# Moving the rectified copy of the first products from VectorE to ScalarE in a top-1 expert layer

## The chip, the cores and the metric

The kernel runs on one core of a Trainium2 chip. The metric is the device time of one execution in microseconds; lower is better. Runs of the kernel before gave 573.87, 574.97 and 576.40 us (median 574.97).

## The reference, cut to what matters

The reference has three parts in a row: a windowed attention with block summaries, a layer with one expert per token, and a dense layer with the Mish function. The change lies in the second part:

```
logits = x @ w_gate + modality_bias[modality_id]      # 1536 tokens, 8 experts
e_idx = argmax(logits); gate_w = softmax(logits)[e_idx]
for e in range(8):
    mask = e_idx == e
    h = maximum(x[mask] @ w1[e], 0)                   # 512 -> 1024
    out[mask] = gate_w[mask] * (h @ w2[e])            # 1024 -> 512
```

How the tokens spread over the experts depends on the inputs. With those used here, three experts get tokens.

## The kernel before, in words

Attention works through 12 tiles of 128 tokens. Then the tokens are sorted by expert and cut into slots of 128 rows, each slot with one expert. Slot 0 is peeled and runs with plain fp32; twelve more slots follow in loops over j. An outer loop over r goes through the experts in use ("runs"). Then stage two, the dense layer, goes through 3 blocks of 512 tokens with 16 steps each.

Products are made of split operands: each fp32 operand has a high half (rounded) and a low half (the rest), and a product is three matmuls, high x high, high x low and low x high. ScalarE makes high halves by a cast (`split_piece`, L1145, for weights; `keep_slot`, L1149, `keep_hidden`, L1201, `keep_yT`, L1197, for rows); VectorE then makes low halves by a subtraction (`low_piece`, L1364; `low_slot`, L1592; `low_hidden`, L1659; `low_yT`, L1666). The weights of an expert come in 8 pieces of 512 KB: pieces 0 to 3 are w1, pieces 4 to 7 are w2. SP loads a piece of the next expert (L385) when VectorE has made the low half of the present one.

All order is written out by hand: each engine has its own list of instructions, and counting semaphores join them. For one slot j TensorE does (`expert_slot`, L942):

- the first products, in two halves n = 0, 1 of 512 columns, 12 matmuls each, into banks 0 and 1 (L955); each half raises `h_psum`
- `turn_hidden(j, 0)`: four transposes of h_slot's first half (L649, waits for `h_made`), `turn_y(j)`, the output of the slot before, `turn_slot(j + 1)`, the next slot's rows, and `turn_hidden(j, 1)`
- the output products, 24 matmuls (L975); the first of each half of 12 wait for `hT_hi`, the ninth for `hT_lo`, the fifth for the low half of the weights.

VectorE's list for a slot (L1669) begins with `activate(j, 0)` and `activate(j, 1)`, which take the maximum of a bank and 0 into h_slot (L1655). Then come `low_hidden(j, 0)`, `low_yT(j)`, `low_hidden(j, 1)`, `low_slot(j + 1)`. ScalarE's list (L1203) is `keep_y(j)` (L1192, the scaled output of the slot before), `keep_hidden(j, 0)`, `keep_yT(j)`, `keep_hidden(j, 1)`, `keep_slot(j + 1)`. Ahead of the first slot of a run, ScalarE has `split_piece` for pieces 4 to 7 and VectorE `low_piece` for the same; behind its last slot both have pieces 0 to 3 of the next run. In the peeled slot 0, ScalarE already takes the rectified copies (`first_activate`, L1157).

Of the kernel before, what the change touches and what calls it, by code (L numbers as in the profile page):

```python
# [14 lines left out]
ALU = mybir.AluOpType  # L15
# [24 lines left out]
def bass_block_summary_attention__top1_moe__mish_mlp_kernel(  # L40
# [55 lines left out]
    with ExitStack() as ctx:  # L96
        def sb(name, shape, dt=F32, c=ctx):
            return c.enter_context(nc.sbuf_tensor(name, shape, dt))

        def sem(name):  # L100
            return ctx.enter_context(nc.semaphore(name))

        bank = ctx.enter_context(nc.psum_tensor("bank", [P, 8, 512], F32))
# [135 lines left out]
        h_slot = sb("h_slot", [P, F], F32, slot_bufs)  # L239
# [28 lines left out]
        s = {n: sem(n) for n in names}  # L268
# [786 lines left out]
        def _(act):  # L1055
# [85 lines left out]
            def split_piece(r, p, wait=None):  # L1141
                act.wait_ge(s[f"raw_loaded{p}"], 16 * (r + 1))
                if wait is not None:
                    act.wait_ge(*wait)
                a.copy(e_split[:, p // 4, 0, p % 4 * PIECE:(p % 4 + 1) * PIECE], e_raw[:, p, :]).then_inc(s["e_hi"], 1)  # L1145

            def keep_slot(j, at=5):
                act.wait_ge(s["xTs_psum"], j + 1)
                a.copy(xT_slot[:, 0], bank[:, at, :].rearrange("p (c n) -> p c n", n=P)).then_inc(s["xTs_hi"], 1)  # L1149
# [2 lines left out]
                act.wait_ge(s["xTs_psum"], 1)  # L1152
                a.copy(xT_first[:, :, :], bank[:, 7, :].rearrange("p (c n) -> p c n", n=P)).then_inc(s["xTs_hi"], 1)

            def first_activate(n):
                act.wait_ge(s["h_psum"], n + 1)
                a.activation(h_slot[:, n * 512:(n + 1) * 512], bank[:, n, :], ACT.Relu).then_inc(s["h_made"], 1)  # L1157

            def first_hidden(n):
# [11 lines left out]
            split_piece(0, 2)  # L1171
            split_piece(0, 3)
            split_piece(0, 4)
            first_activate(0)

            act.wait_ge(s["dve_step"], GATE_STEP)
            a.activation(g_exp[:, 1], g_exp[:, 0], ACT.Exp).then_inc(s["gate_exp"], 1)
            split_piece(0, 5)
            first_hidden(0)
            split_piece(0, 6)  # L1180
            first_activate(1)
            split_piece(0, 7)
            first_hidden(1)

# [4 lines left out]
            def keep_y(j):  # L1189

                act.wait_ge(s["y_psum"], j)
                a.activation(y_slot[:, :], bank[:, 4, :], ACT.Copy, scale=gate_slot[:, bass.ds(j, 1)]).then_inc(s["y_made"], 1)  # L1192

            def keep_yT(j):
                p0 = act.value_load(table[0:1, T_START, bass.ds(j, 1)], min_val=0, max_val=N)
                act.wait_ge(s["yT_psum"], j)
                a.copy(yT[:, 0, :, bass.ds(p0, P)], bank[:, 6, :].rearrange("p (c n) -> p c n", n=P)).then_inc(s["yT_hi"], 1)  # L1197

            def keep_hidden(j, n):
                act.wait_ge(s["hT_psum"], 2 * j + n + 1)  # L1200
                a.copy(hT_slot[:, 0, 4 * n:4 * n + 4, :], bank[:, 2 + n, :].rearrange("p (c n) -> p c n", n=P)).then_inc(s["hT_hi"], 1)  # L1201

            def expert_slot(j):  # L1203
                keep_y(j)
                keep_hidden(j, 0)
                keep_yT(j)
                keep_hidden(j, 1)
                keep_slot(j + 1)
# [6 lines left out]
            with act.Fori(1, end) as j:  # L1215
                expert_slot(j)
# [4 lines left out]
            with act.Fori(1, runs) as r:  # L1221
                start = act.value_load(table[0:1, T_FIRST, bass.ds(r, 1)], min_val=2, max_val=SLOTS)
                end = act.value_load(table[0:1, T_FIRST, bass.ds(r + 1, 1)], min_val=3, max_val=SLOTS)
                for p in range(4, PIECES):

                    split_piece(r, p, (s["y_psum"], start) if p == 4 else None)
                with act.Fori(start, end) as j:
                    expert_slot(j)
                for p in range(4):

                    split_piece(r + 1, p, (s["h_psum"], 2 * end) if p == 0 else None)
# [60 lines left out]
        def _(dve):  # L1292
            d = nc.vector
# [296 lines left out]
            def low_slot(j):  # L1590
                dve.wait_ge(s["xTs_hi"], j + 1)
                d.tensor_tensor(xT_slot[:, 1], bank[:, 5, :].rearrange("p (c n) -> p c n", n=P),  # L1592
                                xT_slot[:, 0].bitcast(F32), ALU.subtract).then_inc(s["xTs_lo"], 1)
# [56 lines left out]
            end = dve.value_load(first_end[0:1, 0:1], min_val=2, max_val=SLOTS)  # L1650
            dve.wait_ge(s["starts_made"], 1)

            def activate(j, n):
                dve.wait_ge(s["h_psum"], 2 * j + n + 1)
                d.tensor_scalar(h_slot[:, n * 512:(n + 1) * 512], bank[:, n, :], 0.0, None, ALU.max).then_inc(s["h_made"], 1)  # L1655

            def low_hidden(j, n):
                dve.wait_ge(s["hT_hi"], 2 * j + n + 1)
                d.tensor_tensor(hT_slot[:, 1, 4 * n:4 * n + 4, :], bank[:, 2 + n, :].rearrange("p (c n) -> p c n", n=P),  # L1659
                                hT_slot[:, 0, 4 * n:4 * n + 4, :].bitcast(F32), ALU.subtract).then_inc(s["hT_lo"], 1)  # L1660

            def low_yT(j):

                p0 = dve.value_load(table[0:1, T_START, bass.ds(j, 1)], min_val=0, max_val=N)
                dve.wait_ge(s["yT_hi"], j)
                d.tensor_tensor(yT[:, 1, :, bass.ds(p0, P)], bank[:, 6, :].rearrange("p (c n) -> p c n", n=P),  # L1666
                                yT[:, 0, :, bass.ds(p0, P)].bitcast(F32), ALU.subtract).then_inc(s["yT_lo"], 1)

            def expert_slot(j):  # L1669
                activate(j, 0)  # L1670
                activate(j, 1)
                low_hidden(j, 0)
                low_yT(j)
                low_hidden(j, 1)
                low_slot(j + 1)

            with dve.Fori(1, end) as j:
                expert_slot(j)
# [4 lines left out]
            with dve.Fori(1, runs) as r:  # L1683
                start = dve.value_load(table[0:1, T_FIRST, bass.ds(r, 1)], min_val=2, max_val=SLOTS)
                end = dve.value_load(table[0:1, T_FIRST, bass.ds(r + 1, 1)], min_val=3, max_val=SLOTS)
                for p in range(4, PIECES):
                    low_piece(r, p)
                with dve.Fori(start, end) as j:
                    expert_slot(j)
                for p in range(4):  # L1690
                    low_piece(r + 1, p)
# [107 lines left out]
```

## Time and profile before

| | |
|---|---|
| Median of 3 runs | 574.97 us |
| Profiled execution, its time | 576.3 us |
| Profiled execution, its span | 574.5 us |
| TensorE matmuls | busy 544.2 us, 95% of the span |
| TensorE weight loads | 438.8 us, 76% |
| VectorE | 409.7 us, 71%, 917 instructions |
| ScalarE | 287.8 us, 50%, 570 instructions |
| GpSimd | 67.2 us, 12% |

Busy shares are averages over stages with different limits. Matmuls overlap, so that their rows, added up, are longer than the time that they fill. In timelines the first column is the start and the second the length, in us; a row with "x24" merges 24 instructions, and what stands in brackets is the idle time of the engine ahead of it and what ended that. "PEld" is TensorE's weight load, "DVE" VectorE, "ACT" ScalarE. The trace has slots 1 to 12 from 140.9 to 296.0 us.

### The profile page before, as it was taken

What the parts mean: (1) busy time and instruction counts of PE and PEld (TensorE: products, weight loads), DVE (VectorE), ACT (ScalarE), POOL (GpSimd) and SP (SyncE); (2) the same over time, 40 slices, a digit from 0 to 9 for tenths busy, and PEclk for the clock granted to TensorE, in tenths of its full rate; (3) what the DMA queues carried; (4) which work ended last, traced back from release to release, by engine and by line L of the source; (5) the groups of instructions that cost most, each with busy time, mean ns of one, the idle gap of its engine ahead of it and who ended that gap; (6) DMA issues with size and microseconds to landing.
All of it is one profiled execution on the core that took longest, in us unless ns stands there. A gap on an engine that the chain in (4) does not pass through costs nothing.

```text
span 574.5 us, 9148 instructions
## 1 busy us (share of the span) xinstructions
PE 544.2 (95%) x2950; PEld 438.8 (76%) x2951; DVE 409.7 (71%) x917; ACT 287.8 (50%) x570; POOL 67.2 (12%) x142
## 2 busy tenths in 40 slices
PE   5798999999999998999999999998999999999994
PEld 4577688765888887788886777787888888888883
DVE  6877767879333339722369999999788787887782
ACT  4676677774223237522266565655345345444441
POOL 5100100003333300000400000000300000300002
PEclk9899999999999999999999999999899999999998
DMA  9981422571530018100203232200200000100001
GB/s 195 193 180 44 99 65 71 197 277 37 190 140 19 19 37 309 21 18 18 82 11 110 76 108 82 66 1 0 75 0 1 0 1 0 73 0 0 0 0 74
DMA packets 57630, 41.47 MB, mean 72 GB/s; under 512 B 33408, under 2 KB 47744, under 8 KB 57600
## 3 DMA queue, kind: packets, MB, share of 16 engines
q1 hardware_dynamic: 52912, 34.23, 21.0%
q0 software_dynamic: 2464, 6.83, 3.7%
q10 hardware_dynamic: 2224, 0.04, 0.2%
q8 instruction: 16, 0.26, 0.2%
q14 instruction: 14, 0.11, 0.1%
HBM read 38.32 MB, written 6.30 MB: 78 GB/s over the span
## 4 chain that ended last, share of the span: by engine, by line
PE 67%; DVE 16%; ACT 8%; issue 4%; DMA 3%; POOL 1%; DVEq 0%; SPq 0%; POOLq 0%; ACTq 0%
PE bank L1023 15%; PE bank L1009 14%; PE bank L975 10%; PE bank L955 10%; PE bank L649 5%; DVE w_split_all L1720 3%; PE bank L732 2%; ACT act_l L1244 2%; DVE act_r L1707 2%; PE bank L700 2%; DVE g_split L1733 2%; DVE act_e L1701 2%; ACT act_l L1246 2%; PE bank L726 2%; PE bank L750 2%
## 5 line engine op out<-in xcount | busy, mean ns | idle before, releaser
L1023 PE MATMUL bank<-w_split_all,g_split 128*128 128x512 f32 x564 | 138.6, 395 | 2.2 <-ACT w_raw L1261 1.6
L1009 PE MATMUL bank<-yT,w_split_all 128*128 (+1 forms) x576 | 138.9, 390 | 0.8 <-DVE w_split_all L1720 0.8
L1023 PEld LDWEIGHTS bank<-w_split_all,g_split 128*128 128x128 f32 x564 | 105.4, 189 | 29.2 <-ACT g_split L1254 5.2
L1009 PEld LDWEIGHTS bank<-yT,w_split_all 128*128 128x128 f32 x576 | 108.4, 189 | 23.8 <-issue 1.2
L1244 ACT ACTIVATE act_l<-act_e,twos 128x512 f32<-128x512 f32 x48 | 34.8, 724 | 73.0 <-DVE act_e L1701 73.0
L1655 DVE TENSOR_SCALAR h_slot<-bank 128x512 f32<-128x512 f32 x24 | 16.4, 690 | 74.7 <-PE bank L955 74.5
L975 PE MATMUL bank<-e_split,hT_slot 128*128 128x512 f32 x288 | 68.5, 393 | 0.0
L955 PE MATMUL bank<-e_split,xT_slot 128*128 128x512 f32 x288 | 67.4, 390 | 0.0
L955 PEld LDWEIGHTS bank<-e_split,xT_slot 128*128 128x128 f32 x288 | 54.0, 188 | 11.2
L975 PEld LDWEIGHTS bank<-e_split,hT_slot 128*128 128x128 f32 x288 | 53.2, 188 | 10.5
L1238 ACT ACTIVATE act_e<-bank 128x512 f32<-128x512 f32 x48 | 28.6, 596 | 47.9 <-PE bank L1009 47.9
L620 POOL DMA_INDIRECT out_dram<-w_raw,token_now x12 | 12.3, 1023 | 269.2 <-DVE w_raw L1740 199.2
L1091 ACT ACTIVATE probs<-scores,neg_max 128x184 f32<-128x184 f32 x96 | 41.9, 442 | 2.5 <-DVE neg_max L1326 2.5
L1201 ACT CAST hT_slot<-bank 128x512 fp32r<-128x512 f32 x24 | 14.1, 587 | 54.1 <-PE bank L649 53.8
L1707 DVE SCALAR_TENSOR_TENSOR act_r<-act_e,act_l 128x512 f32<-128x512 f32 x48 | 33.3, 693 | 7.0 <-ACT act_l L1246 0.9
L1699 DVE TENSOR_SCALAR act_e<-act_e 128x512 f32<-128x512 f32 x48 | 20.5, 427 | 24.7 <-ACT act_e L1238 24.7
L1701 DVE SCALAR_TENSOR_TENSOR act_e<-act_e 128x512 f32<-128x512 f32 x48 | 33.2, 693 | 1.6
L1710 DVE SCALAR_TENSOR_TENSOR act_r<-act_r,act_l 128x512 f32<-128x512 f32 x48 | 33.2, 692 | 1.6
L1728 DVE SCALAR_TENSOR_TENSOR act_g<-act_e,bank 128x512 f32<-128x512 f32 x48 | 33.0, 688 | 1.7
L1733 DVE TENSOR_TENSOR g_split<-act_g,g_split 128x512 fp32r<-128x512 f32 x48 | 32.9, 685 | 0.7 <-ACT g_split L1254 0.7
L1715 DVE TENSOR_TENSOR act_e<-act_e,act_r 128x512 f32<-128x512 f32 x48 | 32.9, 685 | 0.0
L1326 DVE CUSTOM_DVE_ANT_0 scores<-bank,mask 128x184 f32<-128x184 f32 x96 | 27.6, 345 | 6.5 <-PE bank L700 6.2
(254 smaller groups left out, 731.6 us busy)
## 6 DMA issues: line engine op xcount, KB each, us to landing
e_raw<-in_moe_w_dram SPq DMA_DIRECT2D x32, 512.0 KB
w_raw<-in_moe_w_in_dram SPq DMA_DIRECT2D x16, 256.0 KB, 2.8
w_raw<-in_moe_w_out_dram SPq DMA_DIRECT2D x16, 256.0 KB, 3.0
k_raw<-in_k_dram SPq DMA_DIRECT2D x6, 512.0 KB, 6.5
q_raw<-in_q_dram SPq DMA_DIRECT2D x12, 256.0 KB, 3.3
v_tile<-in_v_dram SPq DMA_DIRECT2D x12, 256.0 KB, 5.1
x_store<-x_tile SPq DMA_DIRECT2D x12, 256.0 KB, 3.4
v_side<-v_tile SPq DMA_DIRECT2D x8, 80.0 KB, 3.3
```

The lines of the kernel that those rows point to most:

```text
L955: last = pe.matmul(bank[:, H0 + n, :], xT_slot[:, xp, c, :], e_split[:, 0, wp, c * F + n * 512:c * F + (n + 1) * 512], start=(c == 0 and k ...
L975: last = pe.matmul(bank[:, YB, :], hT_slot[:, hp, c, :], e_split[:, 1, wp, c * DM:(c + 1) * DM], start=(n == 0 and k == 0 and c == 0), sto ...
L1009: last = pe.matmul(bank[:, HIDDEN_BANKS[f % 4], :], w_split(f)[:, wp, 0, c * P:(c + 1) * P], yT[:, yp, c, bass.ds(b * TB, TB)], start=(c = ...
L1023: last = pe.matmul(bank[:, OUT0 + t, :], g_split[:, f % 2, gp, t * P:(t + 1) * P], w_split(f)[:, wp, 1, :], start=(f == 0 and gp == 0 and ...
L1091: last = a.activation(probs[:, kk, hh // 2, PROBS_OF[hh % 2]], scores[:, kk, hh, :], ACT.Exp, scale=-1.0, bias=neg_max[:, kk, hh:hh + 1], ...
L1244: a.activation(act_l[:, :], act_e[:, f % 2, :], ACT.Ln, bias=twos[:, :]).then_inc(s["act_step"], 1)
L1701: d.scalar_tensor_tensor(out=e, in0=e, scalar=2.0, in1=e, op0=ALU.add, op1=ALU.mult).then_inc(s["g_step"], 1)
L1707: d.scalar_tensor_tensor(out=act_r[:, :], in0=act_e[:, f % 2, :], scalar=2.0, in1=act_l[:, :], op0=ALU.add, op1=ALU.mult).then_inc(s["g_st ...
L1710: d.scalar_tensor_tensor(out=act_r[:, :], in0=act_r[:, :], scalar=-2.0, in1=act_l[:, :], op0=ALU.add, op1=ALU.mult).then_inc(s["g_step"], 1)
L1715: d.tensor_tensor(act_e[:, f % 2, :], act_e[:, f % 2, :], act_r[:, :], ALU.mult).then_inc(s["m_made"], 1)
L1728: d.scalar_tensor_tensor(out=act_g[:, :], in0=act_e[:, f % 2, :], scalar=-1.0, in1=bank[:, HIDDEN_BANKS[f % 4], :], op0=ALU.mult, op1=ALU. ...
L1733: d.tensor_tensor(g_split[:, f % 2, 1, :], act_g[:, :], g_split[:, f % 2, 0, :].bitcast(F32), ALU.subtract).then_inc(s["g_lo"], 1)
```

## The change

`activate` leaves VectorE's list for the slots. ScalarE gets it, in the form that the peeled slot had (an activation with Relu in place of a maximum with 0), behind `keep_y(j)` and ahead of `keep_hidden(j, 0)`. Both halves keep their order, their semaphore and what they wait for; the peeled slot calls the same function with j = 0.

```
 ScalarE
-            def first_activate(n):
-                act.wait_ge(s["h_psum"], n + 1)
+            def activate(j, n):
+                act.wait_ge(s["h_psum"], 2 * j + n + 1)
                 a.activation(h_slot[:, n * 512:(n + 1) * 512], bank[:, n, :], ACT.Relu).then_inc(s["h_made"], 1)
...
-            first_activate(0)
+            activate(0, 0)
...
-            first_activate(1)
+            activate(0, 1)
...
             def expert_slot(j):
                 keep_y(j)
+                activate(j, 0)
+                activate(j, 1)
                 keep_hidden(j, 0)
                 keep_yT(j)
                 keep_hidden(j, 1)
 VectorE
-            def activate(j, n):
-                dve.wait_ge(s["h_psum"], 2 * j + n + 1)
-                d.tensor_scalar(h_slot[:, n * 512:(n + 1) * 512], bank[:, n, :], 0.0, None, ALU.max).then_inc(s["h_made"], 1)
...
             def expert_slot(j):
-                activate(j, 0)
-                activate(j, 1)
                 low_hidden(j, 0)
```

## Rows read from the trace of the kernel before

**Rows 1.** Windows: stretch, length, busy (instructions) of PE, PEld, DVE, ACT, POOL; PEclk, DMA share, GB/s

```profile
204.09:216.75 12.66, 12.66 (x66) 10.71 (x65) 6.88 (x9) 6.73 (x9) 1.17 (x2) 1.00 0.11 26
216.75:231.22 14.47, 12.88 (x66) 10.64 (x65) 13.08 (x15) 10.53 (x13) 1.16 (x2) 1.00 0.84 304
231.22:245.40 14.18, 12.87 (x66) 10.63 (x64) 10.05 (x12) 6.74 (x9) 1.15 (x2) 1.00 0.13 19
```

**Rows 2.** Waits from 140 to 300 us: us in total, times, longest us

```profile
PE bank L649 <- DVE h_slot L1655: 2.9, 2, 1.6
```

**Rows 3.** Timeline of slot 6

```profile
204.09 5.40 PEld L955 LDWEIGHTS bank<-e_split,xT_slot 128*128 128x128 f32 x24
...
207.23 0.69 DVE L1655 TENSOR_SCALAR h_slot<-bank 128x512 f32<-128x512 f32 x1 [6.11 <-PE bank L955]
209.53 0.59 PEld L649 LDWEIGHTS bank<-ident,h_slot 128*128 128x128 f32 x4
...
209.96 0.69 DVE L1655 TENSOR_SCALAR h_slot<-bank 128x512 f32<-128x512 f32 x1 [2.03 <-PE bank L955]
...
210.39 0.59 ACT L1201 CAST hT_slot<-bank 128x512 fp32r<-128x512 f32 x1 [5.11 <-PE bank L649]
...
210.96 0.47 PEld L649 LDWEIGHTS bank<-ident,h_slot 128*128 128x128 f32 x4
...
211.40 5.31 PEld L975 LDWEIGHTS bank<-e_split,hT_slot 128*128 128x128 f32 x24
```

**Rows 4.** Timeline of slot 7, the first of its expert

```profile
216.75 5.40 PEld L955 LDWEIGHTS bank<-e_split,xT_slot 128*128 128x128 f32 x24
...
217.23 3.91 ACT L1145 CAST e_split<-e_raw 128x1024 fp32r<-128x1024 f32 x4 [0.66 <-PE bank L975]
218.88 4.63 DVE L1364 TENSOR_TENSOR e_split<-e_raw,e_split 128x1024 fp32r<-128x1024 f32 x4 [0.41 <-issue]
221.03 0.69 ACT L1192 ACTIVATE y_slot<-bank,gate_slot 128x512 f32<-128x512 f32 x1
223.43 1.28 DVE L1655 TENSOR_SCALAR h_slot<-bank 128x512 f32<-128x512 f32 x2
224.16 0.42 PEld L649 LDWEIGHTS bank<-ident,h_slot 128*128 128x128 f32 x4 [2.01 <-DVE h_slot L1655]
...
225.86 5.32 PEld L975 LDWEIGHTS bank<-e_split,hT_slot 128*128 128x128 f32 x24
```

**Rows 5.** Timeline of slot 8, VectorE

```profile
233.06 4.63 DVE L1364 TENSOR_TENSOR e_split<-e_raw,e_split 128x1024 fp32r<-128x1024 f32 x4 [0.20 <-issue]
...
237.61 1.28 DVE L1655 TENSOR_SCALAR h_slot<-bank 128x512 f32<-128x512 f32 x2
```

**Rows 6.** Instructions that write h_slot: ns min/median/max, first and last start

```profile
L1655 DVE TENSOR_SCALAR h_slot<-bank x24: 680/692/693, 144.8 to 289.2; 128x512 f32<-128x512 f32 x24
L1157 ACT ACTIVATE h_slot<-bank x2: 597/597/597, 126.6 to 131.0; 128x512 f32<-128x512 f32 x2
```

**Rows 7.** Timeline of ScalarE behind the turns of slot 7

```profile
226.65 0.59 ACT L1149 CAST xT_slot<-bank 128x512 fp32r<-128x512 f32 x1
...
227.13 3.90 ACT L1145 CAST e_split<-e_raw 128x1024 fp32r<-128x1024 f32 x4
```

**Rows 8.** Window behind the transfer of the third expert's weights, columns as in group 1

```profile
230.00:232.00 2.00, 2.00 (x11) 1.65 (x10) 2.00 (x3) 1.34 (x3) 0.00 (x0) 1.00 0.03 10
```

**Rows 9.** Timeline of TensorE at two block boundaries of stage two

```profile
401.24 4.41 PE L1023 MATMUL bank<-w_split_all,g_split 128*128 128x512 f32 x12 [1.62 <-ACT w_raw L1261]
...
490.23 2.88 PE L1023 MATMUL bank<-w_split_all,g_split 128*128 128x512 f32 x12
```

**Rows 10.** Window of stage two, columns as in group 1

```profile
404.00:406.00 2.00, 2.00 (x6) 1.52 (x6) 1.84 (x3) 1.35 (x2) 1.39 (x3) 0.50 0.34 131
```

**Rows 11.** Timeline of ScalarE in the peeled slot

```profile
126.62 0.60 ACT L1157 ACTIVATE h_slot<-bank 128x512 f32<-128x512 f32 x1 [1.49 <-PE bank L879]
127.12 0.27 ACT L1177 ACTIVATE g_exp<-g_exp 128x96 f32<-128x96 f32 x1
```

## The prediction

> **What bounds the kernel now.** I read the page's busy shares first: TensorE is busy 95% of the span, VectorE 71%, ScalarE 50%, so a change that moves work between the last two counts only where TensorE waits for one of them. The edited functions run only in the expert loop, from 140.9 us (slot 1) to 296.0 us, where stage two begins. So I cut that loop by slot, from the first weight load of one slot to that of the next, and compared lengths. There are twelve such slots, and three experts are in use: slots 1 to 6 have the first, slot 7 the second, slots 8 to 12 the third. Slot 6 takes 12.66 us, and so does each slot that isn't the first of its expert; slot 7 takes 14.47 and slot 8 takes 14.18 [rows 1]. The granted clock is 1.00 in all of them, so the difference is waiting. The list of waits names it: among TensorE's matmuls and weight loads of this stretch, apart from a short start-up, only the turning of h_slot waits, twice, for VectorE's rectified copy (2.9 us of idle time in the matmul rows) [rows 2]. The lengths of the slots count it whole: 1.81 + 1.52 = **3.33 us**.
>
> The timelines show how it comes about. In slot 6 [rows 3] the first copy starts at 207.23 and the second at 209.96, both when their products are finished; the turn of the first half is loaded at 209.53, that is 5.44 after the slot's start, and the second products start a copy 5.87 after it; the output products are loaded at 211.40 (7.31). No wait. In slot 7 [rows 4] VectorE has first the low halves of four pieces of w2, from 218.88 to 223.51, in its queue ahead of the copies. The copies start at 223.43, though their first products were there at 216.75 + 3.14 = 219.89, and the turn is loaded at 224.16 where 222.19 was due. Slot 8 is the same: pieces from 233.06 to 237.69, then the copies at 237.61 [rows 5].
>
> **The change, part by part.** It removes 24 copies from VectorE (690 ns each, 16.4 us busy) and puts 24 on ScalarE. A copy with that shape and source is in the trace, in the peeled first slot: 597 ns [rows 6]. So 24 x 0.597 = 14.3 us are added to ScalarE and 16.4 us taken from VectorE. The position matters more than the size: they come behind keep_y(j) and ahead of keep_hidden(j, 0), keep_yT, keep_hidden(j, 1), keep_slot(j+1), and of the casts of the next expert's pieces. No DMA is issued by ScalarE, VectorE or by the moved step here; SP's loads of pieces wait for VectorE's low halves (unmoved), and GpSimd's gathers for TensorE's turns.
>
> *Ten slots without a wait (1 to 6, 9 to 12).* The first copy runs from 207.23 to 207.83 and is wanted at 209.53. The second runs from 209.96 to 210.56 and is wanted at 210.96, where the second half is turned. Behind it keep_hidden(j, 0), now at 210.39, must wait. Adjacent ScalarE instructions start 0.48 us apart where nothing else holds them (226.65, then 227.13) [rows 7], so it starts between 210.44 (with that overlap) and 210.56 (without): 0.05 to 0.17 later. It then ends between 211.03 and 211.15, and its reader, the load of the output products, is at 211.40. Cost 0, with 0.25 us of cover; if that were gone, each further 0.1 us would cost 0.1 us in each of twelve slots. A lower bound below nothing is excluded, since TensorE has no idle time in these slots to give. The later copies feed low halves that TensorE wants 1.9 us or more after the output's start.
>
> Against the move stands a rule of the Trainium skill, "ScalarE: Activation LUTs", section Rules for kernel authors: relu and max belong on VectorE, not on ScalarE. By it the new copies would be the slower ones and might eat the 0.25 us; here they read fp32 from PSUM and the two rows of group 6 say the opposite by 0.09 us, so I let the rows decide.
>
> *Slot 7.* ScalarE's queue holds the casts of the same four pieces (217.23 to 221.14) and keep_y (221.03 to 221.72) [rows 4], so it is free two microseconds before VectorE. The first copy starts at 221.62 (overlap) or 221.72 and ends at 222.22 or 222.32; the turn is due at 222.19. That is 0 to 0.13 us late; I take 0, since in the trace a load runs some tenths ahead of its matmul. The second copy starts with its products at 216.75 + 5.87 = 222.62 and ends at 223.22, and is wanted about 1.4 us after the first turn. keep_hidden ends by 223.81, and the output is due at 216.75 + 7.31 = 224.06. What is late next? VectorE still ends its four pieces at 223.51; the output wants the low weights four matmuls on (about 225.0) and the low half of the hidden rows eight matmuls on (about 225.9), and that one runs from 223.8 to 224.5. So nothing is late, and slot 7 takes 12.66: gain 1.81 (1.68 at the least).
>
> *Slot 8.* It now starts at 229.41 instead of 231.22. All that ScalarE and VectorE do behind the turns of slot 7 starts 1.8 earlier too: the casts of w1's pieces from 227.13 [rows 7] to 225.3. The one thing that doesn't move is the weights' transfer. The casts of w2's pieces come at 229.9 (were 231.7), and the transfer is over by 230, as the DMA share of 0.03 from there on shows [rows 8]. Only the fourth of those casts would meet the very last piece, some 3 us later. Then slot 8 repeats slot 7: 12.66, gain 1.52 (0 if the first pieces land only just before 227.13).
>
> *Stage two* has no edit and no timer: its loads, low halves and stores are released by steps that all move by the same amount. I cost it at nothing.
>
> **Sum:** 12 x 0 - 1.81 - 1.52 = -3.33 us. The profiled execution took 576.3 us (span 574.5), which gives 573.0; it lies 1.3 above the median of the runs, 574.97. Against the median: **571.6 us**, 0.58% less. About 0.5% (2.87 us) is what a measurement of this kernel can tell from no change; the bound lies at 572.1, only 0.5 us from the forecast.
>
> **Rivals.**
> *Part of the gain comes.* In slot 8 the pieces of w1 have landed when the casts come at 227.13, and no row tells how long they had lain there. If the first landed only just then, the next slot can't start sooner and slot 7's gain is lost again: 574.97 - 1.52 = 573.4. For it: 4 MB pass between 215 and 230. Against: 4 of 8 pieces are wanted, and they are the first issued. The same result comes if ScalarE has its own late point in a first slot (0.13 each: 571.9). Chance 0.15.
>
> *The clock falls elsewhere.* At the first block boundary of stage two, TensorE idles 1.6 us, and the twelve matmuls from 401.24 take 4.41 us, where the twelve after the next boundary take 2.88 [rows 9]; the granted clock is 0.50 in the window from 404, the lower level of 1.2 GHz [rows 10]. That is 1.5 us, and some tenths more after. The three runs differ by 2.5 us, about such an event. It may be missing or come twice once the stretch before it has shifted: 569.8 or 573.5, chance 0.12, more for the first, since two idle gaps of TensorE go.
>
> *ScalarE becomes the bound: slower.* The place is keep_hidden(j, 0) behind the second copy, twelve times. It costs nothing until it is 0.42 us later than now (210.98 against 211.40); beyond, 12 times the excess. It cancels the gain at 0.42 + 3.33/12 = 0.70, and gives 0.5% slower at 0.42 + 6.20/12 = 0.94. For it: in a first slot the casts and keep_y are ahead on that queue. Against: the forecast is 0.17 at most. Were the pipe to stop for another copy's length before and behind each copy, keep_hidden would be 0.17 + 1.19 = 1.36 later: 12 x 0.94 - 3.33 = +7.9, **582.9**. That is a cost that no row has, as a reload of the function's table would be: but the trace has Relu and Exp starting 0.50 apart with no load between [rows 11]. Chance 0.05. The Trainium skill, "ScalarE: Activation LUTs", section What ACT_TABLE_LOAD costs, gives about 2.66 us for a switch; at one switch per slot the estimate would be some 27 us slower. The rows of group 11 agree that there is none.
>
> *It does not do what it says:* 575.0, if the copies waited for something else as long. The 3.33 us are bound to VectorE's four pieces in both slots, so 0.03.
>
> **How the numbers follow.** The forecast has 0.65. With the scatter of medians, about 0.7 us, it falls below 572.1 three times in four: 0.49, and within 0.5% for the other 0.16. The three runs' own spread is larger, but holds the clock's event, which is counted apart. The clock's case adds 0.10 to faster and 0.02 to same; the partial one 0.05 and 0.10; so 0.64 faster, 0.31 same with the case of no effect, 0.05 slower. The range takes in the missing clock event below and the partial gain above: 569.8 to 573.8.
>
> **What would show it.** Slots 7 and 8 at 12.6 to 12.8 us, and no row of TensorE's waits that names h_slot; the copies on ScalarE at 0.60 us, the first of slot 7 starting about 4.9 us after the slot's start; keep_hidden(j, 0) 0.05 to 0.17 later than 6.30 after the start in the ordinary slots, and these still 12.66; VectorE's four pieces followed by a short wait for hT_slot. It is wrong if ordinary slots grow (ScalarE late) or slot 8 starts late with casts that wait for a transfer.

## The result, and the profile after

The changed kernel takes 571.57 us (median of 5 runs, 570.35 to 572.60), the one before 575.93 (5 runs, 573.87 to 576.40). The ratio on record is 0.9937 with a 95% interval of [0.9919, 0.9955]: 0.63% faster. It is not the quotient of these two medians, which is 0.9924 and lies near the edge of the interval. The profiled execution took 572.6 us with a span of 570.8.

The busy row of the page after stands against the table of before: VectorE has 24 instructions less and 16.3 us less work (16.4 were forecast), ScalarE 24 more and 12.7 us more (14.3 were forecast). Busy time counts overlapping instructions once, and behind a copy the next ScalarE instruction starts before the copy ends: in slot 6 two copies of 0.60 us add 1.09 us.

```profile
PE 542.7 (95%) x2950; PEld 437.5 (77%) x2951; DVE 393.4 (69%) x893; ACT 300.5 (53%) x594; POOL 67.2 (12%) x142
```

The windows of slots 6, 7 and 8, cut at the first weight loads, answer to [rows 1] (length, busy of PE, PEld, DVE, ACT, POOL, clock, DMA):

```profile
203.80:216.46 12.66, 12.66 (x66) 10.71 (x65) 5.50 (x7) 7.82 (x11) 1.17 (x2) 1.00 0.09 27
216.46:229.11 12.65, 12.65 (x66) 10.71 (x64) 11.82 (x13) 11.50 (x15) 1.15 (x2) 1.00 0.95 344
229.11:241.79 12.68, 12.68 (x66) 10.71 (x65) 8.87 (x10) 7.70 (x11) 1.15 (x2) 1.00 0.14 24
```

Slots 7 and 8 have lost 1.82 and 1.50 us, and slot 6 kept its 12.66. The ten slots without a wait take 12.59 to 12.66 us in both kernels. From the start of slot 1 to the start of stage two it was 296.02 - 140.89 = 155.13 us and is now 292.40 - 140.60 = 151.80: **3.33 us less**. From there to the end of the span, stage two takes 278.5 us before and 278.4 after, and slot 1 starts 0.29 earlier (nothing ahead of it was edited). Together that is the 3.7 us between the spans.

The timeline of slot 7 after, to be held against [rows 4]:

```profile
216.46 5.40 PEld L955 LDWEIGHTS bank<-e_split,xT_slot 128*128 128x128 f32 x24
...
216.94 3.90 ACT L1145 CAST e_split<-e_raw 128x1024 fp32r<-128x1024 f32 x4 [0.65 <-PE bank L975]
218.60 4.63 DVE L1366 TENSOR_TENSOR e_split<-e_raw,e_split 128x1024 fp32r<-128x1024 f32 x4 [0.42 <-issue]
220.75 0.67 ACT L1192 ACTIVATE y_slot<-bank,gate_slot 128x512 f32<-128x512 f32 x1
221.32 0.58 ACT L1157 ACTIVATE h_slot<-bank 128x512 f32<-128x512 f32 x1
221.96 0.54 PEld L649 LDWEIGHTS bank<-ident,h_slot 128*128 128x128 f32 x4
222.13 0.60 PE L649 MATMUL bank<-ident,h_slot 128*128 128x128 f32 x4
222.33 0.60 ACT L1157 ACTIVATE h_slot<-bank 128x512 f32<-128x512 f32 x1 [0.43 <-PE bank L955]
...
222.83 0.58 ACT L1201 CAST hT_slot<-bank 128x512 fp32r<-128x512 f32 x1
...
223.44 0.69 DVE L1657 TENSOR_TENSOR hT_slot<-bank,hT_slot 128x512 fp32r<-128x512 f32 x1 [0.20 <-ACT hT_slot L1201]
...
223.77 5.30 PEld L975 LDWEIGHTS bank<-e_split,hT_slot 128*128 128x128 f32 x24
```

What to see: VectorE's pieces still end at 223.23 (218.60 + 4.63), but the turn of h_slot is loaded at 221.96 with no wait in brackets; ScalarE made the copy meanwhile. The engine that waits now is VectorE, 0.20 us, for the high halves. The load comes 5.50 us after the slot's start, 0.06 later than in an ordinary slot, and its matmul, at 5.67, is on time: in slot 6 load and matmul start at 5.44 and 5.67, so this load had at least 0.06 us of room ahead of its matmul.

In an ordinary slot the place in ScalarE's queue shows. Slot 6 after, to be held against [rows 3]:

```profile
209.67 0.60 ACT L1157 ACTIVATE h_slot<-bank 128x512 f32<-128x512 f32 x1 [2.13 <-PE bank L955]
...
210.16 0.58 ACT L1201 CAST hT_slot<-bank 128x512 fp32r<-128x512 f32 x1
...
211.11 5.31 PEld L975 LDWEIGHTS bank<-e_split,hT_slot 128*128 128x128 f32 x24
```

The cast started 6.30 us after the slot's first load and starts at 6.36 now; the output products still come at 7.31.

Slot 8 gained too. It needs the third expert's w1 pieces, whose casts stand at the end of slot 7, at 225.04, and show no wait for a transfer:

```profile
225.04 3.90 ACT L1145 CAST e_split<-e_raw 128x1024 fp32r<-128x1024 f32 x4
```

### The profile page after: what moved, and what is told of

The parts are those of the page before. It is cut to its first block, busy times and chain, and to the rows that moved or that the text cites. A ratio compares the mean times of both kernels' runs of the same rounds, so it can differ in the third digit from the quotient of the medians.

```text
span 570.8 us, 9148 instructions
## 1 busy us (share of the span) xinstructions
PE 542.7 (95%) x2950; PEld 437.5 (77%) x2951; DVE 393.4 (69%) x893; ACT 300.5 (53%) x594; POOL 67.2 (12%) x142
## 4 chain that ended last, share of the span: by engine, by line
PE 71%; DVE 16%; ACT 6%; issue 3%; DMA 2%; POOL 1%; POOLq 0%; ACTq 0%; DVEq 0%; SPq 0%
PE bank L1023 15%; PE bank L1009 14%; PE bank L975 11%; PE bank L955 11%; PE bank L649 5%; DVE w_split_all L1716 3%; PE bank L732 2%; PE bank L700 2%; ACT act_l L1246 2%; DVE act_r L1703 2%; DVE g_split L1729 2%; DVE act_e L1697 2%; ACT act_l L1248 2%; PE bank L750 2%; PE bank L726 2%
## 5 line engine op out<-in xcount | busy, mean ns | idle before, releaser
L1657 DVE TENSOR_TENSOR hT_slot<-bank,hT_slot 128x512 fp32r<-128x512 f32 x24 | 16.5, 687 | 92.9 <-ACT hT_slot L1201 92.9
L1246 ACT ACTIVATE act_l<-act_e,twos 128x512 f32<-128x512 f32 x48 | 34.8, 725 | 73.2 <-DVE act_e L1697 73.2
L1157 ACT ACTIVATE h_slot<-bank 128x512 f32<-128x512 f32 x26 | 15.5, 596 | 40.0 <-PE bank L955 38.3
L1192 ACT ACTIVATE y_slot<-bank,gate_slot 128x512 f32<-128x512 f32 x13 | 8.9, 688 | 45.1 <-PE bank L975 41.0
```

The source lines that it names most:

```text
L1246: a.activation(act_l[:, :], act_e[:, f % 2, :], ACT.Ln, bias=twos[:, :]).then_inc(s["act_step"], 1)
```

## The experiments

Nine kernels ran. The table has, for each, the median and ratio to the kernel before (with its interval), and from the trace the length of an ordinary slot (the sixth), of slots 7 and 8, and of the stretch from slot 1 to stage two. Each ratio is against runs of the kernel before from the same session as the experiment, and not against the 575.93 of the first row: their medians were 575.27 us (first four experiments), 575.25 (the next three) and 575.10 (the last two). The slots tell far smaller differences apart than the medians do: in the eleven traces slot 1 starts anywhere from 139.8 to 142.3 us, though the work ahead of it is the same in all, while any one slot, where it has no wait, agrees within 0.05 us from trace to trace.

| kernel | median us | ratio | slot 6 | slot 7 | slot 8 | slots 1 to 12 |
|---|---|---|---|---|---|---|
| before | 575.93 | 1 | 12.66 | 14.47 | 14.18 | 155.13 |
| changed | 571.57 | 0.9937 [0.9919, 0.9955] | 12.66 | 12.65 | 12.68 | 151.80 |
| first copy alone on ScalarE | 571.22 | 0.9941 [0.9922, 0.9961] | 12.66 | 13.17 | 12.86 | 152.50 |
| second copy alone on ScalarE | 575.30 | 1.0001 [0.9984, 1.0019] | 12.66 | 14.48 | 14.19 | 155.12 |
| before, short low halves | 571.68 | 0.9934 [0.9916, 0.9952] | 12.66 | 12.64 | 12.66 | 151.76 |
| changed, short low halves | 571.23 | 0.9937 [0.9914, 0.9960] | 12.66 | 12.66 | 12.67 | 151.81 |
| cast ahead of second copy | 578.38 | 1.0049 [1.0029, 1.0069] | 13.18 | 13.19 | 13.20 | 158.13 |
| one more copy | 575.02 | 0.9996 [0.9980, 1.0012] | 12.89 | 12.94 | 12.94 | 154.79 |
| eight small copies more | 579.60 | 1.0077 [1.0048, 1.0107] | 13.29 | 13.37 | 13.38 | 159.83 |
| rows early on ScalarE | 573.02 | 0.9976 [0.9956, 0.9996] | 12.66 | 12.67 | 12.69 | 151.83 |
| all rows on ScalarE | 569.50 | 0.9901 [0.9877, 0.9924] | 12.66 | 12.69 | 12.67 | 151.83 |

### Which of the two copies carries it

In the first kernel ScalarE takes the copy of the first half alone; each half has a semaphore of its own, so that TensorE can tell them apart. The edits of this and the next kernel are shown against the changed kernel.

```
 ScalarE                               VectorE
                 keep_y(j)             +                activate(j, 1)
                 activate(j, 0)                         low_hidden(j, 0)
-                activate(j, 1)
                 keep_hidden(j, 0)
 TensorE
-                pe.wait_ge(s["h_made"], 2 * j + n + 1)
+                pe.wait_ge(s["h_made1" if n else "h_made"], j + 1)
```

> ScalarE takes the rectified copy of the first half alone; VectorE keeps that of the second half. My theory (the turn of the first half waits for a copy that is queued behind VectorE's four pieces): in slots 7 and 8 the turn of the first half comes on time (5.5 us after the slot's first weight load), but VectorE's copy of the second half runs only when the pieces are done, 6.65 to 7.35 us after that load in slot 7, where the turn of the second half is due at 6.87; so TensorE waits about 0.5 us there instead of 1.8, and a little less in slot 8 (pieces done 6.5 after its load). Slots 7 and 8 take 13.1 and 12.9 us, the kernel gains about 2.6 us on the one before, three quarters of the whole change. Rival (it is the total of VectorE's work that counts, shared evenly by the copies): half the gain, 1.7 us, slots 13.6 and 13.4 us. Rival (all of it hangs on the second copy): no gain, 14.5 and 14.2 us.

The timeline of its slot 7:

```profile
216.68 5.40 PEld L955 LDWEIGHTS bank<-e_split,xT_slot 128*128 128x128 f32 x24
...
222.18 0.53 PEld L649 LDWEIGHTS bank<-ident,h_slot 128*128 128x128 f32 x4
...
223.36 0.68 DVE L1656 TENSOR_SCALAR h_slot<-bank 128x512 f32<-128x512 f32 x1
...
224.09 0.42 PEld L649 LDWEIGHTS bank<-ident,h_slot 128*128 128x128 f32 x4 [0.52 <-DVE h_slot L1656]
```

The first turn is on time, the second waits for VectorE's copy behind the pieces. Slots 13.17 and 12.86 leave 0.51 and 0.20 us of wait. That is 2.6 us gained of 3.33, as expected (13.1, 12.9, 2.6). The second kernel is the mirror image: ScalarE has `activate(j, 1)` and VectorE `activate(j, 0)`.

> ScalarE takes the rectified copy of the second half alone; VectorE keeps that of the first half, behind its four pieces. My theory: nothing is gained, since the turn of the first half still waits for VectorE: slots 7 and 8 take 14.47 and 14.18 us as before, the kernel 0 to 0.1 us from the one before; the second copy, once early, is wanted only 1.4 us after the first. Rival (VectorE's total work counts): 1.7 us faster, 13.6 and 13.4 us. Rival (it hangs on the second copy): 3.3 us faster.

Nothing moved: 14.48 and 14.19. So neither the second copy by itself nor the total of VectorE's work was what TensorE waited for. Each copy is late by what its own queue holds ahead of it, and the first one hides the second.

### Is it VectorE's four pieces?

Here the copies stay where they are in each kernel, and only what stood ahead of them on VectorE is shortened. For the second and third expert VectorE makes the low halves of w2 for 8 columns of each piece alone. The other columns keep what stood there, which is the first expert's low halves, as `e_split` has one place for all experts; so the products of these two experts lack their own low halves there, though as many matmuls run.

```
             def low_piece(r, p):
-                cols = slice(p % 4 * PIECE, (p % 4 + 1) * PIECE)
-                d.tensor_tensor(e_split[:, p // 4, 1, cols], e_raw[:, p, :],
+                width = 8 if p >= 4 else PIECE
+                cols = slice(p % 4 * PIECE, p % 4 * PIECE + width)
+                d.tensor_tensor(e_split[:, p // 4, 1, cols], e_raw[:, p, 0:width],
```

> The kernel before, with the low halves of the four w2 pieces of each later expert cut to their first 8 columns on VectorE (the low halves of those weights are left out of the product but for these columns). The copies stay on VectorE. My theory: with nothing long ahead of them the copies start when their products are there (first one about 4.5 us after the slot's load at the latest, when the last piece is cast), so slots 7 and 8 take 12.66 us and the kernel gains 3.3 us on the one before, as much as the whole change. Rival (the copies are late for another reason, such as VectorE's own copy being slower or its loop's start): slots 7 and 8 stay above 13.5 us, gain below 1.5 us.

> The changed kernel with the same cut of VectorE's low halves of the w2 pieces to 8 columns. My theory: in the changed kernel nobody waits for those pieces, so nothing more is gained: slots 7 and 8 at 12.66 us, and 3.3 us below the kernel before, within 0.3 us of the run with the copies on VectorE. Rival (the move saves time by VectorE's lighter load elsewhere, or a rest of the wait is left): another 0.5 us or more below the changed kernel.

The timeline of slot 7 in the first of them, which starts at 217.28:

```profile
221.69 0.17 DVE L1365 TENSOR_TENSOR e_split<-e_raw,e_split 128x8 fp32r<-128x8 f32 x1 [0.79 <-ACT e_split L1145]
221.90 0.69 DVE L1656 TENSOR_SCALAR h_slot<-bank 128x512 f32<-128x512 f32 x1
222.72 0.59 PEld L649 LDWEIGHTS bank<-ident,h_slot 128*128 128x128 f32 x4
```

Behind the last short piece VectorE's copy starts 4.62 us after the slot's start (about 4.5 expected), and the turn is loaded at 5.44, as in an ordinary slot. Both kernels give 12.64 to 12.67 for slots 7 and 8, 3.37 and 3.32 us less over the twelve slots than the kernel before, as much as the changed kernel's 3.33. (Their medians lie 0.45 us apart, where at most 0.3 was expected; over the slots it is 0.05.) VectorE's own copy, at 0.69 us, is quick enough in every slot; the queue ahead of it was the whole cost. And the changed kernel has no rest of that wait left.

### How much room has the place on ScalarE?

First the order: the cast of the first half goes ahead of the second copy.

```
                 activate(j, 0)
-                activate(j, 1)
                 keep_hidden(j, 0)
+                activate(j, 1)
```

> The changed kernel with two steps of ScalarE's list swapped: keep_hidden(j, 0) ahead of activate(j, 1). My theory (place in the queue decides, not size): the second copy can start only behind keep_hidden(j, 0), 6.30 + 0.49 = 6.79 us after the slot's first load, and ends at 7.39, where the turn of the second half is due at 6.87: TensorE waits about 0.55 us in each of twelve slots. Slots take 13.2 us, the kernel 6.6 us more than the changed one, some 3.3 us more than the one before. Rival (such small shifts are hidden, since output products need only the first half): slots at 12.66 us, no difference to the changed kernel.

```profile
213.99 0.60 ACT L1157 ACTIVATE h_slot<-bank 128x512 f32<-128x512 f32 x1
...
214.64 0.42 PEld L649 LDWEIGHTS bank<-ident,h_slot 128*128 128x128 f32 x4 [0.54 <-ACT h_slot L1157]
```

Those rows are of its slot 6, which starts at 207.20: the copy starts at 6.79, and the turn waits for it. The slot takes 13.18, 0.52 more, and all twelve take 6.3 us more than in the changed kernel (6.6 expected). The same two instructions in the other order turn 0.6% faster than before into 0.5% slower.

Then the amount: more copies at the place between `activate(j, 1)` and `keep_hidden(j, 0)`, into a bank that nobody reads. The first kernel has one more, of 512 columns, as shown; the second has eight of 64 columns in its place.

```
                 activate(j, 1)
+                a.activation(bank[:, 7, :], bank[:, 1, :], ACT.Relu)
                 keep_hidden(j, 0)
```

> The changed kernel with one more rectified copy of 512 columns on ScalarE in each slot, into an unused bank, between activate(j, 1) and keep_hidden(j, 0). The trace has keep_hidden(j, 0) 6.36 us after the slot's load and its end at 6.94, with the output products due at 7.31: a cover of about 0.35 us. My theory: one more copy moves it by 0.49, so TensorE waits about 0.15 us per slot; slots take 12.8 us, the kernel 1.8 us more than the changed one. Rival (the cover is larger, as the load of weights runs ahead of the matmul): slots 12.66 us, no difference. Rival (a copy costs its whole length): 0.6 us per slot, 7 us.

> The changed kernel with eight more rectified copies of 64 columns each on ScalarE at the same place, as a larger delay of keep_hidden(j, 0). From an Exp of 96 columns in the trace, behind which the next instruction starts 0.17 us later, I expect 0.15 us each, 1.2 us in all. My theory: the wait is the delay less the cover, 1.2 - 0.35 = 0.85 us per slot; slots take 13.5 us and the kernel 10 us more than the changed one, some 7 us more than the one before. Rival (a first slot of an expert has more cover, or other slots have): less than 8 us. The slope against the run with one more copy, wait per us of delay, should be 1.

The size was wrong in both. The timelines of their sixth slots (the first begins at 205.39, the second at 207.53):

```profile
212.27 0.59 ACT L1201 CAST hT_slot<-bank 128x512 fp32r<-128x512 f32 x1
...
212.91 5.33 PEld L975 LDWEIGHTS bank<-e_split,hT_slot 128*128 128x128 f32 x24 [0.18 <-ACT hT_slot L1201]
```

```profile
213.90 1.02 ACT L1208 ACTIVATE bank<-bank 128x64 f32<-128x64 f32 x8
...
214.72 0.70 ACT L1201 CAST hT_slot<-bank 128x512 fp32r<-128x512 f32 x1
...
215.47 5.31 PEld L975 LDWEIGHTS bank<-e_split,hT_slot 128*128 128x128 f32 x24 [0.60 <-ACT hT_slot L1201]
```

With one more copy the cast ends 7.47 us after the slot's start (6.94 in the changed kernel), 0.53 later, and the slot is 0.23 longer than there. With eight small ones it ends at 7.89, 0.95 later, and the slot is 0.63 longer. The room is thus 0.30 to 0.32 us, about 0.31, and from the one kernel to the other 0.42 us more of delay costs 0.40: a slope close to the 1 that I expected. These made my sums wrong. The room is 0.31, not 0.35, as the products start 0.05 us after the cast's end and not with it. One more copy delays the cast by 0.53, not 0.49. In slots 7 to 12 each slot is 0.05 to 0.09 longer still, since there TensorE begins 0.12 us after the cast's end and not 0.05 (read in slot 10 of both traces). And the eight small copies took 0.82 us, 0.10 each, and not the 0.15 of the guess. Over twelve slots one more copy costs 154.79 - 151.80 = 2.99 us (expected 1.8) and the eight cost 8.03 (expected 10).

### The gap at the block boundary

All nine traces up to here have one gap of 1.6 us in TensorE's row of stage two, at the first block boundary [rows 9], where it waits for the copies of the finished rows. This has nothing to do with the change, but the clock fell behind it, and I had made a rival of that. Two kernels try it. In the first, ScalarE's two copies go ahead of `reciprocal(b, 2)`; in the second ScalarE takes all four there, and VectorE none at these two boundaries (for the last two copies ScalarE raises the semaphore that VectorE raised, so TensorE's waits are as before).

```
                 for f in range(F2C):
                     exps(b, f)
+                    if f == LAG - 1:
+                        keep_rows(b - 1)
                     reciprocal(b, f)
                     high_g(*((b, f - 1) if f >= 1 else (b - 1, F2C - 1)))
-                    if f == LAG - 1:
-                        keep_rows(b - 1)
```

```
 second kernel, also: ScalarE          VectorE
-  for t in range(SUB // 2):           -  if f == LAG - 1:
+  for t in range(SUB):                -      keep_rows(b - 1)
```

> The changed kernel; in stage two ScalarE's two copies of finished output rows (keep_rows) are moved from behind reciprocal(b, 2) and high_g to ahead of them, into a stretch where the trace has ScalarE idle for 2 us. VectorE keeps its two copies where they are. Question: what is the 1.6 us wait at the first block boundary, and does the fall of the clock behind it hang on it? My theory: the wait for ScalarE's copies goes, but four matmuls later TensorE waits for VectorE's copies (the first ends 0.5 us after ScalarE's second in the trace), so TensorE still idles some 1.4 us and only 0 to 0.5 us is gained; the clock can still fall. Rival (ScalarE's copies alone hold TensorE): 1.6 us gained.

> As the run before, but ScalarE takes all four copies of rows there, and VectorE none at the two inner boundaries (the last block as before). This carries the idea of the change to stage two: copies out of PSUM leave the busier engine's queue. My theory: four copies at 0.49 us fit from 0.2 us after the block's last output products to 2.2 us after, TensorE wants the rows' banks 2.7 us after; no wait of 1.6 us, no idle gap, and so no fall of the clock at that place. Gain over the changed kernel 1.6 us, and 3 us against executions of it that show the fall (its profiled one among them): 568.5 to 570.0 us, below both kernels. Rival (VectorE and ScalarE are behind TensorE there anyway, and the wait only comes some steps later): less than 0.5 us gained.

The first one is worse than expected: 573.0 us, ratio 0.9976 against 0.9937 of the changed kernel, where a gain of 0 to 0.5 us on that kernel was expected. Its list of TensorE's waits from 290 us on:

```profile
PE bank L1023 <- DVE w_raw L1736: 3.3, 2, 1.8
```

TensorE waits for VectorE's copies at both boundaries. At the second one there was no wait before. Its timeline shows ScalarE's copies ahead of Ln (L1246) and the Exp behind it there, and VectorE idle for it:

```profile
481.67 1.08 ACT L1263 COPY w_raw<-bank 128x512 f32<-128x512 f32 x2 [2.12 <-PE bank L1023]
482.63 0.74 ACT L1246 ACTIVATE act_l<-act_e,twos 128x512 f32<-128x512 f32 x1
...
484.06 0.69 DVE L1703 SCALAR_TENSOR_TENSOR act_r<-act_e,act_l 128x512 f32<-128x512 f32 x1 [2.00 <-ACT act_l L1248]
...
485.40 1.28 DVE L1736 COPY w_raw<-bank 128x512 f32<-128x512 f32 x2
```

VectorE's copies stand behind that work in its queue, and so they became late in turn. The two waits are 1.81 and 1.48 us where the changed kernel has one of 1.62, and stage two takes 570.3 - 291.61 = 278.7 us in this trace although the clock stays at 1.00 at both. With all four on ScalarE both waits are gone:

```profile
394.01 2.06 ACT L1263 COPY w_raw<-bank 128x512 f32<-128x512 f32 x4 [0.73 <-PE bank L1023]
...
396.53 2.88 PE L1023 MATMUL bank<-w_split_all,g_split 128*128 128x512 f32 x12
```

Stage two takes 567.8 - 292.97 = 274.8 us, against 278.4 in the changed kernel's trace; the median is 569.5, ratio 0.9901. That is the fastest of all kernels here, 1.0% below the one before.

## Why the prediction was right

**The wait and its cause.** I read 3.33 us out of three window lengths and one list of waits, and put it down to four low halves ahead of the copies. The stretch of slots shrank by 3.33 us, and shortening only these low halves gave 3.37 without moving a copy. This is shown.

**Ordinary slots.** I forecast cost 0 and the cast 0.05 to 0.17 later; it is 0.06 later, and the slots take 12.59 to 12.66. The room was sized slightly wrong: I gave 0.42 us from the place that the cast had before (0.25 left behind a delay of 0.17), which would leave 0.36 behind the 0.06 that came. The two kernels with added work show 0.31 left, 0.37 in all, since I let the cast end right when the products are loaded. They also show that the price beyond the room was close for slots 1 to 6, and 0.05 to 0.09 us per slot too low for the other six. The forecast did not hang on either, as the change stays inside the room.

**Slot 7.** The first copy was to start 4.87 us after the slot's start (4.86 measured) and the turn to be late by 0 to 0.13, taken as 0: the load was 0.06 late and the matmul on time. VectorE waits for hT_slot as I had listed (0.20 us). Length 12.65, forecast 12.66.

**Slot 8.** Gain 1.50 for 1.52. The casts of w1's pieces start at 225.04 in place of 227.13; with the 0.29 us that the whole trace is ahead, they came 1.8 us earlier, and they waited for no transfer, so the rival of a partial gain falls.

**ScalarE as the bound.** The rival needed 0.94 us of delay against the kernel before for 0.5% slower. The kernels with added work confirm the mechanism and show its price too low. In the one with eight small copies the cast ends 1.00 us later than in the kernel before; by the rival's sum that is 12 x (1.00 - 0.42) - 3.33 = 3.6 us slower, and the slots show 159.83 - 155.13 = 4.7 us (ratio 1.0077). The change itself has 0.06. The estimate of 27 us for a table switch per slot left the gain of 3.33 out of its sum; nothing hangs on it, as no switch came. The rule of the Trainium skill that I weighed ("ScalarE: Activation LUTs", Rules for kernel authors: relu on VectorE) gives a speed in bf16 as its reason. For this fp32 copy the rows went the other way: ScalarE's copies from PSUM took 0.596 us on average in the trace after, VectorE's 0.690 in that of before. The kernel with short low halves shows that the speed of either engine was not the point. The section What ACT_TABLE_LOAD costs of the same page of the Trainium skill says that back-to-back activations overlap by about 93 ns. The trace roughly agrees: the cast starts 0.49 us behind the start of a copy of 0.60, an overlap of 0.11 us. This overlap kept the delay at 0.06; without it, the cast would have come 0.17 later.

**The size against the median.** The forecast was 571.6, from 574.97 of three runs; 571.57 came out. That it hit this closely is luck: five runs of the changed kernel spread over 2.3 us, and the median of before moved to 575.93 with two more runs. The comparison gives 575.93 - 571.57 = 4.4 us by medians and 3.6 by the ratio [2.6 to 4.7], and 3.33 lies in that. For the profiled execution I had forecast 573.0; it took 572.6.

The rest goes with TensorE's clock. The 60 runs of the kernel before that were made along with the experiments fall into three groups by their mean granted clock: 16 at 0.996 to 0.997 with a median of 573.70 us, 20 at 0.992 to 0.995 with 575.10, and 24 at 0.989 to 0.990 with 576.18. The changed kernel ran once at 0.996 (570.35), three times at 0.994 (middle one 571.57) and once at 0.990 (572.60). Compared within a group the gain is 3.4, 3.5 and 3.6 us. By their times, three of the five runs of before belong to the last group and only one of the changed kernel's, which is why the two medians lie further apart. That the clock makes this difference of time, and not something that goes with both, is not shown.

**The clock's event** was not tied to what I named. I had it hang on the stretch before it shifting, and gave it as missing or doubled. In the trace after it is there as before (the row at 397.52 below). It is missing in other kernels with the same gap, also in the two with short low halves, whose slots are shortened just as those of the changed kernel. The rows of two kernels:

```profile
397.52 4.77 PE L1023 MATMUL bank<-w_split_all,g_split 128*128 128x512 f32 x12 [1.62 <-ACT w_raw L1263]
```

```profile
398.38 3.22 PE L1023 MATMUL bank<-w_split_all,g_split 128*128 128x512 f32 x12 [1.61 <-ACT w_raw L1262]
```

The first row is of the changed kernel, the second of the one with the first copy alone on ScalarE.

## What to carry to other kernels

Look for a short step that the bottleneck engine waits for and that stands behind long, less urgent work in an in-order queue. Moving it to a queue that is free at that moment gains the whole wait, though the wait shows in two slots of twelve only; busy shares would not have told. The new place decides as much: ahead of the cast gains 3.3 us, behind it loses 3.0, and in the stage-two trial half a move only passed the wait on to the other engine, while the whole move gained. The room that is left at the new place can be measured by adding work there, as here 0.31 us.

## What was not expected of the hardware

**The same gap, two clocks.** The gap of 1.6 us at the first block boundary is in nine traces, with no stage-two code changed between them. In four the twelve matmuls behind it take 4.41 to 4.77 us (before, changed, second copy alone, one more copy) and in five 3.22 to 3.25. Twelve take 2.88 elsewhere. The windows tell the difference. The changed kernel, with TensorE idle ahead of it, falls to the lower level, 0.50 of full speed, 1.2 GHz; the kernel with the first copy alone on ScalarE stays at 1.00, 2.4 GHz:

```profile
400.00:402.00 2.00, 2.00 (x6) 0.50 0.34 131
```

```profile
400.00:402.00 2.00, 2.00 (x11) 1.00 0.05 18
```

Stage two takes 278.4 to 278.5 us in the four and 276.8 to 277.0 in the five, so a fall costs about 1.6 us. What decides whether it comes is open: the gap stands ahead of the same work and has the same length. The kernel with rows early on ScalarE adds two gaps, of 1.81 and 1.48 us, and no fall. With the gap gone (all rows on ScalarE) the clock stays at 1.00 around both boundaries, and that trace lies 2.1 us below the five and 3.6 below the four.

**Small copies are cheap, but not for what follows.** Eight copies of 64 columns from PSUM to PSUM start 0.10 us apart. The cast behind them takes 0.70 us in place of 0.59. The reason is open; no run tried it.
